# Where attention gives way to the first MLP: the sums of w_out and the first product moved, and num put ahead of the rounded g

### Which function is being tuned?

```python
for t in range(S):                      # attention, B=2, H=8, S=768, D=64
    state = gamma * state + einsum('bhd,bhe->bhde', k[:, :, t], v[:, :, t])
    y[:, :, t] = scale * einsum('bhd,bhde->bhe', q[:, :, t], state)
h = x @ w_in; g = max(h, 0) + alpha * min(h, 0); x = g @ w_out         # first MLP
h = x @ w_in                                                           # second MLP
P = a[0] + a[1]*h + a[2]*h**2 + a[3]*h**3
Q = 1 + abs(b[0])*abs(h) + abs(b[1])*h**2
out = (P / (Q + 1e-6)) @ w_out
```

### Which lines change?

On VectorE the sums of w_out for the first pair of blocks come one unit later, behind the next unit's masked scores; ScalarE rounds them behind its loop over the units. TensorE issues the first product of the first MLP behind the scores of the last unit, and waits there for the low parts of ten units; the wait for the eleventh follows it. On GpSimd the two splits of each pair come behind the first two low parts of w_out in place of behind all five. In every step of the second MLP but the first, ScalarE makes `num` before it rounds the g of the step before.

```diff
--- before.py
+++ after.py
@@ -473,8 +473,7 @@
                     load_k(u + 4)
                 if u == UNITS - 3:
                     w_raw_hi(0)
-                if u == UNITS - 2:
-                    w_sums_hi(0)
+            w_sums_hi(0)
 
             act.wait_ge(consts_loaded, 48)
             act.wait_ge(one_made, 1)
@@ -615,10 +614,10 @@
                 if first:
                     start_sums(TILES - 1, 0, 2)
                     act.wait_ge(gc_lo_ready, 4 * GP)
-                else:
-                    g_round(n - 1, f - 1)
                 nc.scalar.activation(num[:, f % 2, :], ps, ACT.Identity, scale=a_sb[:, 1:2],
                                      bias=a_sb[:, 0:1]).then_inc(h_read, 1)
+                if not first:
+                    g_round(n - 1, f - 1)
                 act.wait_ge(q_made, n + 1)
                 nc.scalar.activation(guess[:, :], staged[:, 1, :] if first else den[:, :], ACT.Ln, bias=one_eps[:, 0:1]
                                      ).then_inc(logged, 1)
@@ -740,7 +739,7 @@
                     mask_scores(u + 1, (u + 1) % 2)
                 if u + 3 < UNITS:
                     scale_again(u + 3, (u + 3) // 2, (u + 3) % 2)
-                if u == UNITS - 3:
+                if u == UNITS - 2:
                     w_sums(0)
 
             def leaky(n):
@@ -1003,10 +1002,12 @@
             for s in range(BESIDE):
                 split(s)
             for p in range(NP):
-                for i in range(5):
-                    wc_lo(p, i)
+                wc_lo(p, 0)
+                wc_lo(p, 1)
                 for s in beside(p):
                     split(s)
+                for i in range(2, 5):
+                    wc_lo(p, i)
 
             def cubic_times(m, f):
 
@@ -1175,9 +1176,7 @@
 
             for u in range(UNITS):
                 if u == UNITS - 1:
-
                     pe.wait_ge(state_copied, UNITS - 2)
-                    l1_first(0)
                 outputs(u, u % 2)
                 if u == 0:
                     scores(1, 1)
@@ -1190,6 +1189,9 @@
                 if u == UNITS - 1:
                     l1_first(1)
                 else:
+                    if u == UNITS - 2:
+                        pe.wait_ge(x_lo_ready, UNITS - 2)
+                        l1_first(0)
                     pe.wait_ge(x_lo_ready, u + 1)
 
             l1_first(2)
```

### What did one profiled run look like?

How to read it: one execution, slowest core, us unless ns; L and a number is a source line. 1 busy time by engine, 2 the same in 40 slices (tenths; PEclk the granted TensorE clock), 3 DMA queues, 4 the chain that set the end, 5 groups by cost and what they waited for, 6 DMA issues and landing times.

```text
span 583.4 us, 9300 instructions
## 1 busy us (share of the span) xinstructions
PE 573.4 (98%) x3415; PEld 488.6 (84%) x3415; DVE 363.4 (62%) x561; ACT 362.0 (62%) x644; POOL 263.3 (45%) x220
## 2 busy tenths in 40 slices
PE   7998999999999999999999999999999999999997
PEld 6886788888898999889999788888888888888886
DVE  4878576464647657877576867655555455555544
ACT  3545232443545455556455888887787877787874
POOL 0045787576000000000001677787677776676773
PEclk9999899999999999999999999999999999999999
DMA  9998556665899988567562920000100000100001
GB/s 184 224 234 177 199 216 235 227 261 243 328 319 308 347 311 294 207 212 264 197 239 88 367 103 1 1 1 0 72 0 1 1 0 0 73 1 2 0 1 72
DMA packets 70696, 87.59 MB, mean 150 GB/s; under 512 B 42112, under 2 KB 58752, under 8 KB 67584
## 3 DMA queue, kind: packets, MB, share of 16 engines
q1 hardware_dynamic: 58032, 83.92, 43.5%
q10 hardware_dynamic: 12624, 3.15, 3.0%
HBM read 62.42 MB, written 24.64 MB: 149 GB/s over the span
## 4 chain that ended last, share of the span: by engine, by line
PE 95%; DMA 2%; DVE 2%; ACT 1%; issue 0%; SPq 0%; ACTq 0%; DVEq 0%
PE bank L1229 22%; PE bank L1116 15%; PE bank L1117 15%; PE bank L1118 15%; PE bank L1162 14%; PE bank L1139 7%; PE bank L1063 2%; PE bank L1103 2%; PE bank L1052 2%; DMA raw_k<-in_k 1%; DMA raw_q<-in_q 1%; PE bank L1075 1%; PE bank L1095 1%; PE bank L1248 1%; DVE wsum L715 0%
## 5 line engine op out<-in xcount | busy, mean ns | idle before, releaser
L1014 POOL TENSOR_TENSOR upper<-upper,hsq 128x512 f32<-128x512 f32 x48 | 62.1, 1294 | 217.1 <-ACT upper L609 217.1
L1116 PE MATMUL bank<-x_hi,w_in 128*128 128x512 f32 (+1 forms) x384 | 150.9, 393 | 2.7 <-DVE x_lo L696 2.2
L1117 PE MATMUL bank<-x_lo,w_in 128*128 128x512 f32 (+1 forms) x384 | 150.3, 391 | 0.0
L1118 PE MATMUL bank<-x_hi,w_in 128*128 128x512 f32 (+1 forms) x384 | 150.1, 391 | 0.0
L1229 PE MATMUL bank<-w_out,g_hi 128*128 128x512 f32 x376 | 115.7, 389 | 0.0
L886 DVE SCALAR_TENSOR_TENSOR bank<-bank,guess 128x512 f32<-128x512 f32 (+1 forms) x48 | 33.0, 688 | 97.0 <-ACT guess L626 97.0
L1116 PEld LDWEIGHTS bank<-x_hi,w_in 128*128 128x128 f32 x384 | 72.6, 189 | 17.9 <-DVE x_lo L696 2.4
L1118 PEld LDWEIGHTS bank<-x_hi,w_in 128*128 128x128 f32 x384 | 72.4, 188 | 15.5
L1117 PEld LDWEIGHTS bank<-x_lo,w_in 128*128 128x128 f32 x384 | 72.7, 189 | 13.8
L1229 PEld LDWEIGHTS bank<-w_out,g_hi 128*128 128x128 f32 x376 | 70.6, 188 | 14.6
L1026 POOL TENSOR_TENSOR g_lo<-g,g_hi 128x512 fp32r<-128x512 f32 x47 | 63.5, 1351 | 28.1 <-ACT g_hi L572 28.1
(11 more groups left out here) (114 smaller groups left out, 915.1 us busy)
## 6 DMA issues: line engine op xcount, KB each, us to landing
wc_even<-kept_combinations SPq DMA_DIRECT2D x8, 1792.0 KB, 8.0
wc_odd<-kept_combinations SPq DMA_DIRECT2D x8, 1792.0 KB, 7.3
staged<-in_moe_w_in SPq DMA_DIRECT2D x32, 256.0 KB, 3.3
staged<-in_moe_w_out SPq DMA_DIRECT2D x32, 256.0 KB, 4.7
kept_combinations<-wc_even SPq DMA_DIRECT2D x4, 1792.0 KB, 7.3
kept_combinations<-wc_odd SPq DMA_DIRECT2D x4, 1792.0 KB, 6.7
kept_w<-w_out SPq DMA_DIRECT2D x13, 512.0 KB, 4.3
w_out<-kept_w SPq DMA_DIRECT2D x13, 512.0 KB, 5.3
```

The lines of the kernel that those rows point to most:

```text
L1014: pool.tensor_tensor(upper[:, f % 2, :], upper[:, f % 2, :], hsq[:, :], ALU.mult).then_inc(p_half, 1)
L1116: nc.tensor.matmul(ps, hi, xh, start=kc == 0, stop=False)
L1117: nc.tensor.matmul(ps, hi, xl, start=False, stop=False)
L1118: last = nc.tensor.matmul(ps, lo, xh, start=False, stop=kc == KC - 1)
```

### How fast was the old version?

| | us |
|---|---|
| Median of 3 runs (585.08 to 585.29) | 585.14 |
| The profiled execution's own time | 585.13 |
| Its span | 583.4 |
| TensorE matmuls, busy in the span | 573.4 (98%) |
| VectorE busy | 363.4 (62%) |
| ScalarE busy | 362.0 (62%) |
| GpSimd busy | 263.3 (45%) |

### Faster or slower?

Slower: a run takes 4.2% more time than it did.

The kernel became slower: 609.53 us (median of four runs, 608.75 to 610.47) against 585.18 us (also four, 585.08 to 585.29), a ratio of 1.0417 with a 95% interval of 1.0399 to 1.0435. The profiled execution took 609.14 us against 585.13: 24.0 us more.

The account below looks back on a forecast made before the run. TensorE was taken to bound the kernel, busy 573 of 583 us. Second product 3.7 us earlier, less a new bank wait, left a net gain of 2.2: 585.1 - 2.2 = 582.9 us, range 581.4 to 584.5.

Parts of the forecast that it names:

- the low parts left behind are needed several products later: GpSimd's order beside the first MLP: splits put ahead only come earlier, the overtaken low parts are not needed soon; no cost counted.
- The end of attention: From last scores to third product of the first MLP: second product 3.7 us earlier, third 2.2 us earlier, the net gain.
- the low clock behind the hole: From 50 to 70 us, clock 0.91: if 3.6 us at half level, some 1.8 us lost, regained with the change.
- The new wait: Before the first MLP's third product: TensorE, done at 63.6, waits until 65.2 for its bank, 1.6 us.
- num ahead of the rounded g: Second MLP: num fills ScalarE's wait for g's buffer; TensorE does not wait in that stage, counted as 0.
- The way to the other side: Attention's end: new 1.6 us wait drops the clock, costing 1.8 us again, later sums another microsecond; 585.7 us; slower 0.05.

### Why was the prediction wrong?

**The main cause.** The prediction forecast 582.9 us and counted nothing for GpSimd's new order, in which the two splits of w_in of each pair come ahead of the last three low parts of the sums of w_out, because "the low parts left behind are needed several products later". That step failed. With GpSimd's order alone put back the changed kernel took 582.99 us in place of 609.53; with the new order alone put into the kernel before, that took 611.26 in place of 584.88 us. The order opened three holes of 6.1, 6.1 and 7.1 us on TensorE (19.3 us in all), and the half clock behind them cost another 8.0 us.

**What was overlooked in it.** The claim looked only at TensorE as the user of the low parts. VectorE is held by them too: the next pair's sums of w_out overwrite the buffer that GpSimd's last three low parts read, and behind these sums, in VectorE's order, stands the operation that frees TensorE's PSUM bank. And a split is not always GpSimd's own work: from split 11 on (the first is 0), ScalarE rounds the high half, and for splits 12, 14 and 15 this rounding stands behind one that waits for a second product of TensorE to end. So the new order closed a loop over four engines: a second product ends, ScalarE rounds the raw w_out and then the split, GpSimd makes the split's low half and then the three low parts, VectorE makes the sums and then frees the bank, TensorE goes on. One turn took 11.5 us (from 100.0 to 111.5), and TensorE has 5.4 us of work to fill it. In the kernel before the low parts stood ahead of the split, were done at 98.7 us, and the loop was open. Taking out the one link at ScalarE, by rounding those splits ahead of the waiting operation, brought 582.91 us with GpSimd's new order in place. With the new order kept only for the pairs whose splits GpSimd rounds itself, the kernel took 582.03 us.

Of the 11.5 us, 2.0 are VectorE's sums running slower beside GpSimd's low parts (3.7 in place of 1.6 us); over the three holes this is some 7 of the 19.3 us. Sums as slow cost TensorE only 0.3 us where the splits were rounded ahead, so they lengthen the holes and do not open them.

**The end of attention: right in the trace, not shown in the time.** The prediction forecast that the first product, moved ahead, would fill the 2.16 us hole at attention's end, that the low clock behind the hole would go, and that the third product would then wait 1.6 us for its bank's release, a net gain of 2.2 us. Measured from the last scores the third product came 2.7 us earlier, and the granted clock from 50 to 70 us rose from 0.91 to 1.00. The new wait was 0.97 us: the release's operations began 2.4 us behind the second product's start and not 2.8, and that product ended 3.0 us behind its start and not 2.7. But some 1.6 of the 2.7 us are the clock, and the kernel before does not lose them each time: of 31 executions measured beside the experiments 17 had a mean granted clock of 1.000 (median 583.07 us) and 14 one of 0.994 to 0.997 (median 586.0 us). Against all of them (median 583.6 us) the changed kernel with GpSimd's order put back had a ratio of 0.9978 (0.9953 to 1.0002). That its 582.99 us all but meets the forecast of 582.9 us is therefore in part luck: it lies 0.6 us below the kernel before as measured beside it, and not 2.2.

**num ahead of the rounded g: nearly right.** It was counted as 0, since TensorE does not wait in the middle of the second MLP. TensorE waited once, near that MLP's start, for num of the second block, which stood behind the first rounded g. That is 0.5 us in the trace of the kernel before, and with GpSimd's old order the kernel took 583.63 us with num behind the rounded g and 582.99 us with it ahead.

**The way to the other side** that was named, the new wait at attention's end dropping the clock, did not come about: 0.97 us of idling left the granted clock at 1.00. What the forecast 1.6 us would have done no run shows.

### What carries over to other kernels?

When work is moved ahead in one engine's order, make two lists: all that the moved work waits for on other engines, and all that then waits for what it has overtaken, releases of buffers included and not only uses of data. Where a path leads from the second list back to the first through the engine that sets the time, the move closes a loop, and one turn of it must fit into the work that this engine still has. An idle row in the trace of before shows the danger: GpSimd already waited 4.92 us for ScalarE's split there, harmlessly, and the low parts were put behind just that wait.

### What did the runs show of the hardware?

A hole on TensorE cost more than its length here. After each of the three holes of over 6 us the next 12 matmuls started 0.43 us apart in place of 0.227, for about 5 us; the granted clock was 0.51 from 111.48 to 116.66 us, the lower level, 1.2 of 2.4 GHz. The Trainium skill, page TensorE: Matmul & The Clock Gate, Part 1: The HAM clock gate, gives 426.7 ns between starts at 512 columns at the lower level; the 0.43 us here agree.

Two shorter idle times differ. Behind the 2.16 us at attention's end, among attention's small matmuls, the profiled execution of the kernel before ran with a mean granted clock of 0.88 from 56 to 70 us, while after the 0.97 us wait of the kernel after it stayed at 1.00. This was not the same in every execution: of 31 others of the kernel before, measured beside the experiments, 17 had a mean granted clock of 1.000 over the whole kernel and 14 one of 0.994 to 0.997. Where in these the clock dropped was not traced.

VectorE's three sums of w_out took 1.6 us at 154.61 us of the kernel after, where GpSimd was idle, and 3.7 us at 106.36 us, where GpSimd's subtractions ran beside them. That the one slows the other fits these rows; no run tests it alone.
